# Holding back the later row gathers of an expert layer until the first slot is done

**Trace summary.** One profiled execution on the slowest core, in us unless ns is written; L12 is line 12 of the kernel. 1 busy time (PEld: TensorE's weight loads), 2 busy tenths in 40 slices (PEclk: granted clock), 3 DMA queues, 4 the chain that ended last, 5 costly groups with the idle time before them and its releaser, 6 DMA issues.

```text
span 972.0 us, 27195 instructions
## 1 busy us (share of the span) xinstructions
PE 918.4 (94%) x10970; PEld 781.9 (80%) x10971; DVE 461.4 (47%) x948; ACT 422.2 (43%) x753; POOL 193.9 (20%) x146
## 2 busy tenths in 40 slices
PE   5688999999989999999999999995999999999998
PEld 4677777888878888878888888773989999899997
DVE  6999579546844585458532252430233323222221
ACT  4126754654555446544643555510333333333332
POOL 3000000000000000000000052436366633376311
PEclk9689999999999999999999999976899999999999
DMA  7009748633844366436543867046365733362100
GB/s 319 4 20 344 299 165 291 240 131 133 275 164 142 142 223 224 147 126 189 191 144 103 296 227 301 26 166 208 130 221 220 264 129 138 130 261 74 64 23 7
DMA packets 33153, 167.66 MB, mean 172 GB/s; under 512 B 4862, under 2 KB 8100, under 8 KB 27170
## 3 DMA queue, kind: packets, MB, share of 16 engines
q1 hardware_dynamic: 26402, 136.47, 39.4%
q0 software_dynamic: 6560, 29.70, 8.5%
q10 hardware_dynamic: 96, 0.10, 0.0%
HBM read 143.04 MB, written 23.40 MB: 171 GB/s over the span
## 4 chain that ended last, share of the span: by engine, by line
PE 85%; DVE 8%; issue 4%; DMA 1%; ACT 1%; POOL 1%; ACTq 0%; DVEq 0%; POOLq 0%
PE HP L1237 7%; PE ACC L1250 7%; PE HP L1238 6%; PE HP L1239 6%; PE ACC L1251 6%; PE ACC L1252 6%; PE ACC L1656 5%; PE ACC L1655 5%; PE ACC L1657 4%; PE HP L1624 4%; PE HP L1626 4%; PE HP L1625 4%; PE P L1635 3%; PE P L1115 2%; PE AUX L1263 1%
## 5 line engine op out<-in xcount | busy, mean ns | idle before, releaser
L486 ACT ACTIVATE relu<-HP 128x512 f32<-128x512 f32 x96 | 57.4, 598 | 208.4 <-PE HP L1239 208.4
L381 POOL TENSOR_TENSOR we_l<-raw_e,we_h 128x768 fp32r<-128x768 f32 x16 | 29.7, 1874 | 585.3 <-ACT we_h L520 585.3
L802 DVE TENSOR_TENSOR h_l<-h,h_h 128x512 fp32r<-128x512 f32 x96 | 66.4, 692 | 154.9 <-ACT h_h L494 154.9
L1237 PE MATMUL HP<-x_h,ring 128*128 128x512 f32 x288 | 118.6, 412 | 1.6 <-DVE x_l L795 1.6
L1250 PE MATMUL ACC<-h_h,ring 128*128 128x512 f32 x288 | 117.0, 406 | 2.8 <-DVE h_l L802 2.8
L1238 PE MATMUL HP<-x_h,ring 128*128 128x512 f32 x288 | 113.2, 393 | 0.0
L1239 PE MATMUL HP<-x_l,ring 128*128 128x512 f32 x288 | 113.0, 393 | 0.0
L1251 PE MATMUL ACC<-h_h,ring 128*128 128x512 f32 x288 | 112.7, 391 | 0.0
L1252 PE MATMUL ACC<-h_l,ring 128*128 128x512 f32 x288 | 112.5, 391 | 0.0
L1655 PE MATMUL ACC<-we_h,hT_h 128*128 x240 | 84.7, 353 | 4.7 <-issue 4.7
L1466 POOL TENSOR_TENSOR we_l<-raw_e,we_h 128x1536 fp32r<-128x1536 f32 (+2 forms) x24 | 83.8, 3515 | 19.2 <-DMA we_h<-in_w 18.8
(11 more groups left out here) (224 smaller groups left out, 1715.0 us busy)
## 6 DMA issues: line engine op xcount, KB each, us to landing
ring<-w_scratch SPq DMA_DIRECT2D x80, 768.0 KB, 4.5
raw_e<-in_w SPq DMA_DIRECT2D x16, 1536.0 KB
w_scratch<-ring SPq DMA_DIRECT2D x16, 768.0 KB, 4.5
we_h<-in_w POOLq DMA_DIRECT2D x6, 1536.0 KB, 9.2
kT<-in_kT SPq DMA_DIRECT2D x6, 1024.0 KB, 9.1
kk<-in_k SPq DMA_DIRECT2D x6, 1024.0 KB, 7.2
qT<-in_qT SPq DMA_DIRECT2D x6, 1024.0 KB, 8.9
we_h<-in_w POOLq DMA_DIRECT2D x6, 1024.0 KB, 6.1
```

Of the source, the lines that this page charges most:

```text
L1237: pe.matmul(HP[n % 2][:, :], win_h[:, cols], x_h[:, k, :], start=k == 0, stop=False)
```

**Old kernel.**

- time, median of 3: 952.38 us (949.81 to 954.65)
- span of the profiled execution: 972.0 us
- PE busy: 918.4 us (94%)
- POOL busy: 193.9 us (20%)
- chain that ended last: PE 85%, DVE 8%, issue 4%

**Task.**

```python
def _moe2_ref(x, w_gate, w1, w2):          # x 3072x384, w1 8x384x1024, w2 8x1024x384
    logits = x @ w_gate
    expert_idx = np.argmax(logits, axis=1)
    logits_shift = logits - logits.max(-1, keepdims=True)
    probs = np.exp(logits_shift)
    probs /= probs.sum(-1, keepdims=True) + 1e-09
    gate_w = probs[np.arange(N), expert_idx]
    for e in range(E):
        mask = expert_idx == e
        h = np.maximum(x[mask] @ w1[e], 0.0)
        out[mask] = gate_w[mask, None] * (h @ w2[e])
```

**Patch.** POOL issues the gathers of slots 0 to 7, then waits until `slots_done` is 2, which is when `down(0)` has ended, and goes on with the gathers of slots 8 to 25. Nothing else is changed.

```diff
@@ -1478,6 +1478,7 @@
         pool.wait_ge(routed, 2)
         for s in range(FIRST):
             gather(s, first_rows[s])
+        pool.wait_ge(slots_done, 2)
         for g in range(len(GROUPS) - 1):
             for s in range(*GROUPS[g]):
                 gather(s, group_in[g % 2])
```

**Estimate beforehand.** PE was taken to set the pace once its code has run once, with its first pass slowed by gathers. 952.4 less 7.7 us (left of 14.5 after POOL's give-back) gave 944.7; expected 945 us, 8 in 10 between 940 and 953.

**Outcome.** Change in run time: +1.3%.

| | before | after |
|---|---|---|
| median of 4 timed runs | 953.51 us (949.81 to 958.55) | 964.17 us (961.77 to 966.6) |
| span of the profiled execution | 972.0 us | 964.9 us |
| ratio, 95% interval | | 1.013 (1.0095 to 1.0165) |

The changed kernel is slower by 1.3%: 10.7 us between the medians, 12.4 us by the ratio. The two profiled spans say the opposite. That is the first thing to explain: the profiled execution of before took 13 to 22 us longer than its four timed runs, and the one of after is within the spread of its timed runs.

The account below looks back on a forecast made before the run.

Parts of the forecast that it names:

- slot 0's end at 682 us: First pass of the expert loop: the profile had slot 0's result copied at 682.61 us, taken as the state to improve.
- slot 0 end 14.5 us sooner: First pass on PE: with gathers 9 to 26 cleared out, slot 0 ends near 667.5 us, not 682.
- the 7.7 us: Slot 8 on PE, expert 3's first: second piece ready at 735.6 us, wanted at 743.3; gain left after POOL's give-back.
- the slow pass as code fetched behind gathers: PE, first pass, 668 to 673 us: busy 2.43 of 5 us because its code is fetched behind POOL's gathers.
- The chain that gives time back: POOL after slot 0: 18 gathers, 23.5 us, about 3 us landing; expert 2's weights at 694.3, second piece at 705.3.
- The other side: First pass itself slow: slot 0 still ends at 682, weights 14 us later against 7.7 us room; about 959 us; slower 0.12.

**Why the prediction was wrong.**

**The main cause.** The change makes POOL resume 12.4 us later against PE than in an undisturbed execution of the kernel before (ninth gather 1.0 us after slot 0's result, not 11.3 us before it). Because POOL works in program order, the weights of expert 2, which PE first uses at slot 5, move by the same 12.4 us. There were 4.2 us of room in an undisturbed execution (the low part of W1 is made in pieces; the second was ready at 686.2 and wanted at 690.3). So PE reaches the seventh matmul of slot 5's first multiplication, which needs that piece, 8.5 us late (705.21; it would have been 694.44 + 2.27 = 696.7). The 12 matmuls from there run 0.43 us apart in place of 0.23, 2.3 us more; another 0.7 us is lost at slot 8, where PE waits for POOL again. That is 11.5 us, and 12.4 us (9.0 to 15.7) were timed. The wait at slot 8 sets the sum: expert 3's second piece had 2.0 us of room (ready at 717.1, wanted at 719.1) and is 13.4 us late, 12.4 us by the change and 1.0 us by a longer chain on POOL. That makes 11.4 us. With slot 5's matmuls at full clock PE would by this have waited 2.3 us more at slot 8, so the half clock is no separate part of the loss. When the wait was left in and 8 of the 18 gathers after it (with the last five) were put behind expert 3's weights, the kernel took 951.36 us, as before. When POOL was made late by spare work in place of the wait, the kernel took 964.05 us.

**The step that failed: taking slot 0's end at 682 us as the state that the change would improve.** The forecast had slot 0 end 14.5 us sooner by the change and took the 7.7 us of this that POOL would not give back off the timed 952.4 us. The 14.5 us were read from a profiled execution in which PE issued five matmuls in 5 us while gathers ran. That execution had a span of 972.0 us beside timed runs of 950 to 955 us, and both numbers were known. Some 20 us had to be in the trace that the timed runs did not have, and most of it is slot 0: its result came 40.0 us after the ids (the list of rows to gather), in place of 23.1 us, so the slow first pass is 16.9 us. In three more profiled executions of the unchanged kernel the result of slot 0 came 23.1 to 23.5 us after the ids, with the gathers in flight, so an ordinary execution has no such 14.5 us to win. The 35 timed runs of it in the round of the first of them lie between 947.6 and 959.9 us. Taken off the slow execution's own 972.0 us the forecast's 7.7 us give 964.3 us, and the profiled execution of the changed kernel took 964.9 us.

**The reading of the slow pass as code fetched behind gathers** was not borne out either. With POOL's order changed, slot 0's result came 23.1 us after the ids both with the gathers held back and with them in flight. In the changed kernel itself it came after 25.2 us; 1.4 us of the difference is the first eight matmuls of slot 0, which ran at half clock there. In the slow stretch itself the DMA queues of the trace before, 662 to 682 us, hold the gathers alone:

```profile
DMA packets 959, 2.92 MB, mean 146 GB/s; under 512 B 245, under 2 KB 245, under 8 KB 959
## 3 DMA queue, kind: packets, MB, share of 16 engines
q0 software_dynamic: 959, 2.92, 49.3%
```

The page of that profile lists instruction packets under queues q8 and q14 (75 packets, 1.23 MB, so 16 KB each on q8); none falls into those 20 us, though PE halts eleven times in 24 matmuls, all of them in slot 0's multiplication by W2. The Trainium skill, page "Runtime: NRT & Kernel Launch", section "Instruction fetch mechanics", says that instructions are refilled in blocks of 16 KiB, 256 instructions at a time. The 16 KB packets of q8 agree with that size, and halts at nearly every second matmul don't look like blocks of 256. What made that one execution slow stays open: it did not come again.

**The chain that gives time back was right.** POOL's 18 gathers at 1.30 us and the landing of the last were to bring expert 2's weights at 694.3; they started at 693.85. Its second low piece was forecast for 705.3, and PE went on with it at 705.21. Only the point from which to measure was wrong: against a slot 0 that ended at 682 the weights were not late, against the real one they are. In part the agreement is luck: the ids came 1.8 us earlier than in the trace that the forecast was read from, and the half clock at slot 5 was not in it.

**The other side came near with sizes that were off.** It gave 959 us: slow issue in every first pass, and weights 14 us later against 7.7 us of room, which was read at expert 3's first slot. The reason was wrong, since the first pass is not slow in an undisturbed execution, but the loss had that form, and the wait at expert 3's first slot does set it. The room there is 2.0 us in an undisturbed execution (5.7 us less), POOL is 12.4 us late (1.6 us less), and its chain up to that piece is 1.0 us longer: 959 + 5.7 - 1.6 + 1.0 = 964 us.

**What to carry to other kernels.**

Before reading gains from a trace, compare its span with the timed runs: if it is longer by more than their spread, look for the stretch that holds the difference and don't build on it until another trace shows it too. When an engine works in program order, a wait put in front of cheap work also delays everything behind it. Look for each thing that the critical engine needs from it, and measure the room up to there, for the later ones too: here the first place had 4.2 us, the next 2.0 us. Reordering took the whole cost away, but the new order, with the wait or without it, was not faster than the kernel before.

**What the runs showed of the hardware that was not expected.**

After PE had waited, it went on at half clock. In the changed kernel the granted clock fell from 1.00 to 0.50 (2.4 to 1.2 GHz) while PE was waiting near 700 us, and the matmuls after the wait started 0.43 us apart in place of 0.23. In the kernel whose wait lasted one slot longer the granted clock was still half right after the wait:

```profile
704.00:709.00 5.00, 2.92 (x6) 1.83 (x6) 0.00 (x0) 0.00 (x0) 4.89 (x2) 0.50 0.68 280
709.00:714.00 5.00, 4.81 (x11) 3.81 (x12) 0.00 (x0) 0.49 (x1) 5.00 (x3) 0.51 0.78 280
```

In the changed kernel that added 12 x 0.195 = 2.3 us to the wait at slot 5, though nothing to the whole: three slots on PE had to wait for POOL anyway. In the kernel with the longer wait it did count: there expert 3's piece was ready at 739.5 and PE wanted it only at 740.2. In the kernel that waited for up of slot 1 PE waited 1.07 us, then 2.80 us, and the matmuls after the second wait started 0.43 us apart as well, for about 2.7 us. The Trainium skill, page "TensorE: Matmul & The Clock Gate", section "HAM oscillation — how this bites in real kernels", describes PE starting cold again after waiting for data; the trace agrees.

One execution of an unchanged kernel also differed from the rest by 17 us in a single place, with PE waiting for nothing that the profile shows: slot 0's result 40.0 us after the ids once, 23.1 to 23.5 us three times.
